# The last slot tile's third quarter of w2 before sines and z, the first angle product at mid-product, the last store in two halves

**Trace summary.** The page is one execution under the profiler, slowest core; times in us unless marked ns, Lnnn a source line. Parts: engine busy times, 40 slices in busy tenths (PEclk is TensorE's granted clock), DMA queues, the critical chain, the costliest instruction groups (busy, mean ns, idle before and its releaser), DMA issues.

```text
span 422.1 us, 8098 instructions
## 1 busy us (share of the span) xinstructions
PE 410.7 (97%) x2791; PEld 329.0 (78%) x2792; DVE 257.5 (61%) x429; ACT 194.2 (46%) x431; POOL 74.5 (18%) x115
## 2 busy tenths in 40 slices
PE   7898999999999999999999999999999999999996
PEld 3677787468887888888888778888888888888885
DVE  4898997898646327363117595666687646454352
ACT  1698995624647326463247464444433143213110
POOL 2688950221112100121110022200000000000000
PEclk9999999999999999999999999999999999999999
DMA  8995552172989933518130025300000000000012
GB/s 289 392 396 176 176 185 76 52 248 77 382 277 403 374 132 98 200 39 334 50 100 26 0 66 196 113 2 0 0 2 0 26 25 0 27 25 27 25 58 93
DMA packets 18191, 54.50 MB, mean 129 GB/s; under 512 B 2032, under 2 KB 2160, under 8 KB 17904
## 3 DMA queue, kind: packets, MB, share of 16 engines
q1 hardware_dynamic: 14288, 44.13, 29.0%
q0 software_dynamic: 2000, 6.56, 5.2%
q10 hardware_dynamic: 1872, 3.41, 2.1%
HBM read 40.46 MB, written 13.63 MB: 128 GB/s over the span
## 4 chain that ended last, share of the span: by engine, by line
PE 87%; DVE 4%; ACT 4%; issue 2%; DMA 1%; DVEq 1%; POOL 0%; SPq 0%; ACTq 0%; POOLq 0%
PE ps L1573 15%; PE ps L1575 15%; PE ps L1574 15%; PE ps L1717 8%; PE ps L1719 8%; PE ps L1718 8%; PE ps L1435 3%; PE ps L1655 2%; PE ps L1595 2%; PE ps L1416 2%; PE ps L1406 2%; PE ps L1624 2%; PE ps L1463 2%; DMA kfull<-k_full 1%; ACT p L708 1%
## 5 line engine op out<-in xcount | busy, mean ns | idle before, releaser
L1717 PE MATMUL ps<-z_h,mix_h 128*128 128x512 f32 x144 | 56.9, 395 | 0.0
L1719 PE MATMUL ps<-z_h,mix_l 128*128 128x512 f32 x144 | 56.1, 390 | 0.0
L1718 PE MATMUL ps<-z_l,mix_h 128*128 128x512 f32 x144 | 56.1, 390 | 0.0
L1573 PE MATMUL ps<-w_h,hT_h 128*128 128x512 f32 x104 | 42.0, 404 | 0.9 <-DVE w_l L1098 0.8
L1098 DVE TENSOR_TENSOR w_l<-w_raw,w_h (+1 forms) x32 | 37.4, 1219 | 8.4 <-ACT w_h L759 8.4
L708 ACT ACTIVATE p<-s,nmax 128x120 f32<-128x120 f32 x96 | 36.5, 385 | 11.5 <-DVE nmax L941 11.5
L1575 PE MATMUL ps<-w_l,hT_h 128*128 128x512 f32 x104 | 40.7, 391 | 0.0
L1574 PE MATMUL ps<-w_h,hT_l 128*128 128x512 f32 x104 | 40.5, 390 | 0.0
L1573 PE MATMUL ps<-w_h,xT_h 128*128 128x512 f32 x96 | 38.4, 400 | 0.0
L1574 PE MATMUL ps<-w_h,xT_l 128*128 128x512 f32 x96 | 37.4, 390 | 0.0
L1575 PE MATMUL ps<-w_l,xT_h 128*128 128x512 f32 x96 | 37.4, 390 | 0.0
(11 more groups left out here) (263 smaller groups left out, 855.3 us busy)
## 6 DMA issues: line engine op xcount, KB each, us to landing
w_raw<-w SPq DMA_DIRECT2D x32, 512.0 KB, 5.7
mix_raw<-mix SPq DMA_DIRECT2D x6, 768.0 KB, 5.7
kfull<-k_full SPq DMA_DIRECT2D x8, 400.0 KB, 6.6
q_all<-q_t SPq DMA_DIRECT2D x6, 512.0 KB, 7.5
vpad<-v_pad SPq DMA_DIRECT2D x4, 768.0 KB, 8.9
xd<-x_sb SPq DMA_DIRECT2D x12, 256.0 KB, 2.5
ys<-y_sb ACTq DMA_DIRECT2D x12, 256.0 KB
out<-o SPq DMA_DIRECT2D x12, 256.0 KB, 2.0
```

The source lines that it names most:

```text
L1573: pe.matmul(ps[:, bank, :], a_h[:, k, :], w_h[:, n, :], start=(k == 0), stop=False)
L1717: pe.matmul(ps[:, i, :], w_h, zh, start=(jb == 0 and m == 0), stop=False)
L1718: pe.matmul(ps[:, i, :], w_h, zl, start=False, stop=False)
L1719: mm = pe.matmul(ps[:, i, :], w_l, zh, start=False, stop=(jb == TPB - 1 and m == 1))
```

**Old kernel.**

| what | value |
|---|---|
| time, median of 3 runs | 423.3 us (422.81 to 424.49) |
| time of the profiled execution | 423.85 us |
| its span in the profile | 422.1 us |
| TensorE (PE) busy | 410.7 us, 97% of the span |
| VectorE (DVE) busy | 257.5 us, 61% |
| ScalarE (ACT) busy | 194.2 us, 46% |
| share of PE in the chain that ended last | 87% |
| granted TensorE clock | 1.00 of full speed |
| one 128x512 matmul: mean duration shown / step from one to the next in the chain | 0.39 us / 0.23 us |
| store of one output tile, issue to landing | 2.0 us |

**Task.**

```python
theta = x @ w_theta
zr, zi = x * np.cos(theta), x * np.sin(theta)
y = np.einsum('ts,bsd->btd', w_tok_r, zr) + np.einsum('ts,bsd->btd', w_tok_i, zi)
u = x + y
return u + np.maximum(u @ w_ch, 0.0)
```

**Change tried.** Three edits. In the last slot tile both ScalarE and VectorE handle quarters 1 and 2 of w2 before the sines (ScalarE) and the z product (VectorE) of x tile 0, and only quarter 3 after them. The first w_theta product is placed inside the product of the tile before at k = 4 of 8 and not at k = 2. The last output tile is computed and stored in two halves of 256 columns.

```diff
-            for n in range(NT):
+            for n in range(NT - 1):
                 sp.wait_ge(o_done, n + 1)
                 sp.dma_start(out[n // TPB, (n % TPB) * P:(n % TPB + 1) * P, :], o_sb[n % 2][:, :])\
                   .then_inc(out_stored[n % 2], 16)
-            for s in range(2):
-                sp.wait_ge(out_stored[s], 16 * (NT // 2))
+            for i in range(2):
+                c = slice(i * DM // 2, (i + 1) * DM // 2)
+                sp.wait_ge(o_done, NT + i)
+                sp.dma_start(out[B - 1, S - P:S, c], o_sb[(NT - 1) % 2][:, c]).then_inc(out_stored[(NT - 1) % 2], 16)
+            sp.wait_ge(out_stored[0], 16 * (NT // 2))
+            sp.wait_ge(out_stored[1], 16 * (NT // 2 + 1))
...
-            split(end, w2_raw, w2_h, w2_in, w2_hi, 1, 2, known[1])
+            split(end, w2_raw, w2_h, w2_in, w2_hi, 1, 3, known[1])
             sines(0)
-            split(end, w2_raw, w2_h, w2_in, w2_hi, 2, STEPS, known[1])
+            split(end, w2_raw, w2_h, w2_in, w2_hi, 3, STEPS, known[1])
             z_copy(0)
...
-            split(end, w2_raw, w2_h, w2_l, w2_hi, w2_split, 1, 2, known[1])
+            split(end, w2_raw, w2_h, w2_l, w2_hi, w2_split, 1, 3, known[1])
             z_product(0)
-            split(end, w2_raw, w2_h, w2_l, w2_hi, w2_split, 2, STEPS, known[1])
+            split(end, w2_raw, w2_h, w2_l, w2_hi, w2_split, 3, STEPS, known[1])
             z_rest(0)
...
-                    dve.scalar_tensor_tensor(o_sb[j % 2][:, :], ps[:, product_bank(kind, j), :], 0.0, x2(j), ALU.max, ALU.add)\
-                       .then_inc(o_done, 1)
+                    parts = 2 if j == NT - 1 else 1
+                    for i in range(parts):
+                        c = slice(i * DM // parts, (i + 1) * DM // parts)
+                        dve.scalar_tensor_tensor(o_sb[j % 2][:, c], ps[:, product_bank(kind, j), c], 0.0, x2(j)[:, c], ALU.max, ALU.add)\
+                           .then_inc(o_done, 1)
...
-            def product2(t, place, first=False, middle=None, bank=B_Y):
+            def product2(t, place, first=False, middle=None, at=KF // 4, bank=B_Y):
...
-                    if middle and k == KF // 4:
+                    if middle and k == at:
                         middle()
...
-            product2(t, place_of(t), middle=lambda: mix_product(0))
+            product2(t, place_of(t), middle=lambda: mix_product(0), at=KF // 2)
```

**Outcome.** The kernel needs nearly the same time, 0.23% less.

The changed kernel takes 422.63 us (median of 22 runs, 421.22 to 423.79), the kernel before 423.38 us (22 runs, 422.36 to 425.40). The ratio is 0.9977, 95% interval 0.9967 to 0.9986: 0.97 us faster (0.0023 x 423.38), between 0.6 and 1.4 us. It is the ratio of the means, 422.54 and 423.49 us; the two medians differ by 0.75 us, which lies inside the same interval.

The account below looks back on a forecast made before the run. TensorE was taken to bound the kernel, its clock full throughout; 0.5 + 0.3 + 0.1 = 0.9 us off 423.3 us gave a forecast of 422.4 us, range 421.6 to 423.5 us.

Parts of the forecast that it names:

- The first pause: TensorE's wait for x2T_l before the first angle product: worth about 0.5 us, wholly covered by six more matmuls ahead.
- the angle chain: VectorE's work after the first angle product: starts about 0.8 us later, but ScalarE and VectorE wait for that product's end anyway.
- The second pause: TensorE's wait for the third quarter's w_l, worth 0.8 us: gain 0.3 us, 0.4 to 0.5 us left at the fourth.
- z of tile 0: Before the mix: z_l ends near 249.5 us, the product at 249.75, so ready 0.2 us before needed.
- the slow side: Low part of z past the product's end, two stores each half a us later: 423.9 us; slower by over 0.5%: 0.03.
- The end: Tail after the last store's issue, 2.5 us: halves end 0.05 us later, the store moves half the bytes, 0.1 us gained.

**Why the prediction was right.**

Measured: 422.63 us, ratio 0.9977 (0.9967 to 0.9986), 0.97 us gained (the medians alone: 0.75 us); forecast: 422.4 us from 423.3, 0.9 us gained, in three terms of 0.5, 0.3 and 0.1 us for the three edits. The main cause of the gain is that two pauses of a TensorE that is otherwise full at full clock were shortened, 0.53 us at the first angle product and 0.34 us at the last slot tile's w2; a shorter end gave 0.13 us. These are stretches of one trace of each kernel, cut at instructions that both have. Between the pauses and the end nothing changed (167.87 and 167.88 us from the first mix matmul to the last matmul), so all that was won there reached the end.

- **The first pause, forecast 0.5 us.** The first product with w_theta waited for the low part of the transposed x. With six more matmuls of the running product ahead of it, it doesn't. With this edit alone the stretch from the first x transpose to the transposes of the last tile's h fell from 9.59 to 9.05 us and nothing behind it grew. The forecast that the angle chain on VectorE would start about 0.8 us later and cost nothing also held (0.82 us, counted from the first x transpose), but narrowly: its last operation ended at 239.83 us, 0.25 us before VectorE was given the last tile's first w2 quarter, where before that idle was 1.61 us.
- **The second pause, forecast 0.3 us of 0.8.** The third quarter of w2 no longer waits behind z, but the fourth does: VectorE makes two low parts of w2, then z, then the last low part, one right after the other. The measured pause fell from 0.79 to 0.46 us; a wait of 0.4 to 0.5 us was forecast to be left. With this edit alone the stretch from those transposes to the first mix matmul fell from 10.36 to 10.03 us, the same as in the whole change (10.02): the terms add. With the fourth quarter put ahead of z on top of the change, the stretch grew to 11.05 us, since TensorE then stood idle 1.34 us for z's low part. So in each of the three orders that were run TensorE waits for one of VectorE's results: the third quarter (0.79 us lost), the fourth (0.46 us) or z. That VectorE's load sets the 0.46 us rests on this row of work without a gap; no run took work off VectorE, so it is not shown how much of the pause that would give back.
- **z of tile 0, forecast ready 0.2 us before it is needed.** Measured 0.25 (248.34 against 248.59 us). That margin is why the way to the slow side (z late) didn't come about.
- **The slow side that was feared.** It was z and the two stores late by half a microsecond each, for 423.9 us. That sum doesn't come out: 422.4 + 0.5 + 0.5 is 423.4 us, and without any gain from these two edits 423.3 - 0.5 + 1.0 is 423.8 us; only a third half microsecond makes it 423.9.
- **The end, forecast 0.1 us.** Measured 0.13 (3.66 to 3.53 us, and 3.54 us with the last tile in two halves alone), but the terms behind it were off, and that their sum was near is luck. The forecast had the second half of VectorE's work end 0.05 us later, at 0.37 us for each half; it was 0.07 us later, with 0.42 to 0.43 us for each half and 0.76 us for both, as they overlap. It counted nothing for the issuing of the second store, which began 0.07 us after VectorE's end, where the one store's began 0.03 us after it, and took 0.43 us and not 0.33. So the issuing ended 0.21 us later. From there to the end 0.34 us were saved, where the forecast's sum leaves 0.15 for it. Two errors, of 0.16 and 0.19 us, of opposite sign. The Trainium skill, "DMA: Bandwidth & Descriptors", section "Anatomy of one DMA — SWDGE (gpsimd) path", has a transfer's time as a fixed part of about 2.0 us, mostly the receipt of the last byte's write, and bytes / 436e9 s; by it 128 KB less is an estimate of 0.30 us (131072 / 436e9) and the fixed part stays. The trace is near that difference (0.34 us less from the last issue's end to the kernel's end), although these stores are issued by SyncE and not by GpSimd, as that section's are. For the whole time the measurement differs from it and decides: by the section's two parts 256 KB are an estimate of 2.60 us and 128 KB of 2.30, and the traces show 2.0 and 1.8 us from issue to landing.

What the time alone does not show is any single edit: the three, timed alone with 12 runs each, gave 0.9986 (0.9970 to 1.0002), 1.0001 (0.9983 to 1.0019) and 0.9991 (0.9971 to 1.0010), in the order of the bullets, and each interval holds no gain as well as the gain that the edit's trace shows. That each edit gives its part rests on the stretches of the traces, one trace for each kernel. From the first x transpose on, a stretch in the same order of work came out within 0.04 us of itself from kernel to kernel; the one exception is the mix right behind the wait for z's low part, 168.00 us against 167.87 to 167.90.

**What to carry to other kernels.**

When TensorE is full, only its pauses are to be won: list them, count each from the steps around it and not from the idle shown (0.52 shown was 0.79, 0.19 shown was 0.46, as the pipelined end hides part), and see whether the engine that feeds it is itself full. If it is, moving one piece forward pushes another back. Two spare times then bound what is won: that of the next piece that stays where it was (the fourth quarter had 0.42 us, and 0.33 us were won), and that of the piece that was pushed (z had 0.25 us left, and one step further in the same direction lost 1.03 us). And compare traces stretch by stretch between common instructions: two spans differed by 2.1 us, of which the change had made 1.0.

**What was not expected.**

- The part ahead of the change varied by 1.75 us between six single executions (228.87 to 230.62 us), while 168 us of dense matmuls behind it varied by 0.03 us in the five kernels that don't wait for z there. So in these six traces most of the spread of the span comes from the front of the kernel. What in the front makes it isn't settled. TensorE's wait there for GpSimd's key window doesn't explain it: it was 0.7 us in the trace with the longest front and 1.9 us in that with the shortest.
- A matmul that starts after a pause was 0.47 to 0.50 us long in the records, others 0.39, and the step after it 0.30 to 0.33 us instead of 0.23: a pause costs about 0.1 us beyond itself. The same longer record stands behind a group of transposes without any pause (239.36 us in the changed kernel: 0.48 long, 0.31 to the next), so a wait isn't needed for it. What in the change from one kind of matmul to the next costs it is not shown.
- Two stores in a row from SyncE: the issue of the first was shown 0.33 us long, that of the second 0.43 us, and the second was through 0.81 us after the first began. No run cut the last store in more than two, so what a finer cut would do isn't shown.
